# Who forms the first products, how wide the routing-table products are, and where the expert rows are added, in a three-stage fp32 kernel

**Profiler page.** How to read it: one execution, slowest core, us unless ns; L and a number is a source line. 1 busy time by engine, 2 the same in 40 slices (tenths; PEclk the granted TensorE clock), 3 DMA queues, 4 the chain that set the end, 5 groups by cost and what they waited for, 6 DMA issues and landing times.

```text
span 716.0 us, 14067 instructions
## 1 busy us (share of the span) xinstructions
PE 693.3 (97%) x5011; PEld 597.8 (83%) x5011; DVE 446.7 (62%) x622; ACT 289.2 (40%) x529; POOL 168.6 (24%) x202
## 2 busy tenths in 40 slices
PE   5989898999999999999999999999999999999998
PEld 4777787779999999988888888888888888888886
DVE  6999999976788888887564334433443443344332
ACT  1324243431655555565544333433333342334332
POOL 9644444313466666630000000000000000000000
PEclk9999999997999999999999999999999999999999
DMA  8988887154466665644332100400040031001001
GB/s 338 358 295 308 295 296 286 68 206 150 148 226 237 224 237 216 222 146 147 107 70 68 21 0 0 88 0 0 0 88 0 0 72 16 0 0 44 1 1 44
DMA packets 56383, 89.93 MB, mean 126 GB/s; under 512 B 35427, under 2 KB 42271, under 8 KB 51109
## 3 DMA queue, kind: packets, MB, share of 16 engines
q1 hardware_dynamic: 46304, 74.03, 31.2%
q10 hardware_dynamic: 7236, 9.67, 3.8%
q0 software_dynamic: 2816, 5.88, 2.4%
HBM read 73.07 MB, written 17.32 MB: 126 GB/s over the span
## 4 chain that ended last, share of the span: by engine, by line
PE 83%; DVE 10%; issue 4%; POOL 1%; ACT 1%; ACTq 0%; DVEq 0%; POOLq 0%
PE psum L1210 24%; PE psum L1212 24%; PE psum L1211 24%; PE psum L1117 3%; DVE attention L648 3%; DVE attention L667 2%; DVE attention L684 2%; DVE attention L675 1%; PE psum L1174 1%; PE psum L1066 1%; PE psum L1145 1%; PE psum L1206 1%; PE psum L1129 1%; PE psum L1076 1%; PE psum L1047 1%
## 5 line engine op out<-in xcount | busy, mean ns | idle before, releaser
L867 DVE SCALAR_TENSOR_TENSOR last<-last,psum 128x512 f32<-128x512 f32 x96 | 66.0, 688 | 145.1 <-ACT last L1008 145.1
L1008 ACT ACTIVATE last<-psum,three 128x512 f32<-128x512 f32 x96 | 66.2, 689 | 151.2 <-PE psum L1212 151.2
L1210 PE MATMUL psum<-xT_hi,wm_hi 128*128 128x512 f32 x288 | 112.1, 389 | 1.0 <-DVE xT_lo L852 1.0
L1212 PE MATMUL psum<-xT_hi,wm_lo 128*128 128x512 f32 x288 | 112.0, 389 | 0.0
L1211 PE MATMUL psum<-xT_lo,wm_hi 128*128 128x512 f32 x288 | 112.0, 389 | 0.0
L1210 PE MATMUL psum<-g_hi,wm_hi 128*128 128x512 f32 x288 | 112.0, 389 | 0.0
L1211 PE MATMUL psum<-g_lo,wm_hi 128*128 128x512 f32 x288 | 112.0, 389 | 0.0
L1212 PE MATMUL psum<-g_hi,wm_lo 128*128 128x512 f32 x288 | 112.0, 389 | 0.0
L871 DVE TENSOR_TENSOR g_lo<-last,g_hi 128x512 fp32r<-128x512 f32 x96 | 66.5, 693 | 67.3 <-ACT g_hi L1011 67.3
L1011 ACT CAST g_hi<-last 128x512 fp32r<-128x512 f32 x96 | 59.7, 622 | 75.2 <-DVE last L867 75.2
L1210 PEld LDWEIGHTS psum<-xT_hi,wm_hi 128*128 128x128 f32 x288 | 54.1, 188 | 12.8 <-issue 1.6
(11 more groups left out here) (160 smaller groups left out, 1183.7 us busy)
## 6 DMA issues: line engine op xcount, KB each, us to landing
experts<-w_in_dram SPq DMA_DIRECT2D x17, 1536.0 KB, 6.8
attention<-wrkv_dram SPq DMA_DIRECT2D x24, 1024.0 KB, 7.2
attention<-wrkv_dram SPq DMA_DIRECT2D x24, 260.0 KB, 4.1
last<-wm_in_dram SPq DMA_DIRECT2D x16, 384.0 KB, 3.2
xa_dram<-attention ACTq DMA_DIRECT2D x24, 192.0 KB, 2.6
xb_dram<-attention ACTq DMA_DIRECT2D x24, 192.0 KB, 3.2
x_in<-xb_dram SPq DMA_DIRECT2D x60, 64.0 KB, 2.3
out_dram<-last SPq DMA_DIRECT2D x5, 768.0 KB, 3.8
```

The source lines that it names most:

```text
L867: nc.vector.scalar_tensor_tensor(out=g6[i], in0=rel[i], scalar=6.0, in1=FP[i], op0=ALU.min, op1=ALU.mult).then_inc(g6_done, 1)
L1008: nc.scalar.activation(rel[i], FP[i], ACT.Relu, bias=three[:, 0:1]).then_inc(rel_done, 1)
L1210: pe.matmul(dst, a_hi, b_hi, start=first, stop=False)
L1212: return pe.matmul(dst, a_lo, b_hi, start=False, stop=last)
```

**Old kernel.**

| | us |
|---|---|
| median of 3 runs (lowest, highest) | 718.29 (718.0, 719.11) |
| the profiled execution's own time | 718.06 |
| its span in the trace | 716.0 |
| TensorE busy in the span | 693.3 (97%) |
| VectorE busy | 446.7 (62%) |
| ScalarE busy | 289.2 (40%) |
| GpSimd busy | 168.6 (24%) |

**Reference program.**

```python
for t in range(S):                       # B, H, S, D = 4, 8, 768, 48
    cur = np.einsum('bhd,bhe->bhde', u[None] * kt, vt)
    y[:, :, t] = np.einsum('bhd,bhde->bhe', rt, state + cur)
    state = wt[:, :, :, None] * state + np.einsum('bhd,bhe->bhde', kt, vt)
...
do_compute = x @ w_skip > 0              # N, D, E, F = 3072, 384, 8, 1024
xc = x[do_compute]
logits = xc @ w_gate
e_idx = np.argmax(logits, axis=1)
gate_w = probs[np.arange(len(xc)), e_idx]          # softmax of the logits
h = np.maximum(xc[mask] @ w1[e], 0.0)              # per expert e, mask = (e_idx == e)
y[mask] = gate_w[mask, None] * (h @ w2[e])
out[do_compute] = xc + y
...
h = x @ w_in                             # 384 -> 2048
g = h * np.clip(h + 3.0, 0.0, 6.0) / 6.0
return g @ w_out                         # 2048 -> 384
```

**Modification.**

- Attention's start: VectorE instead of GpSimd forms the first chunk's product of rows and keys; ScalarE instead of VectorE spreads the bonus vector over columns.
- Tables: each of the 48 products that make the two tables takes its values repeated, 64 times 4 columns for TAB0 and 5 times 44 columns for TAB, instead of 4 and 44 columns; the idle products between the chunks of TAB0 are gone.
- Expert loop: for all tiles but the last, VectorE forms gate times product plus row in one instruction, where VectorE made the product and GpSimd the sum; the one-hot matrix of the last tile's positions is formed once and not in each tile; ScalarE keeps the next tile's rows before it splits the next first weights, not after.
- The hand-over to the dense layer: the twelve one-hot products that add the last tile run by thirds of the 384 columns, each third signalled when its four products are done, where they ran by parts with all three signals at the end.

```diff
--- before.py
+++ after.py
@@ -201,8 +201,8 @@
         RANK = psum[:, 0, 0:E * UNITS]
         COUNT = psum[:, 1, 0:E]
         GATE = psum[0:UNITS, 3, 0:P]
-        TAB0 = psum[:, 6, 0:FIRST]
-        TAB = psum[:, 7, 0:COLS]
+        TAB0 = psum[:, 6, :]
+        TAB = psum[:, 7, :]
         routing = phase
 
 
@@ -313,6 +313,7 @@
         turns = sem("turns")
         pe_turns = sem("pe_turns")
         sp_turns = sem("sp_turns")
+        dve_turns = sem("dve_turns")
         gx_done = sem("gx_done")
         xgh_done = sem("xgh_done")
         xgl_done = sem("xgl_done")
@@ -532,7 +533,6 @@
                 if more >= 2:
                     scaled(*after(*after(b, c)))
 
-            whole(0, 0)
             scaled(0, 0)
             whole(0, 1)
             scaled(0, 1)
@@ -595,8 +595,7 @@
 
             def sums(t):
                 for i in range(SB):
-                    ready(pool, delta_done, t * SB + i)
-                    pool.sem_inc(turns, 1)
+                    ready(pool, delta_done, i)
                     at = bass.ds((t % 2) * SB + i, 1)
                     nc.gpsimd.tensor_tensor(yg[:, i:i + 1, :], delta[:, i:i + 1, :], x_keep[:, at, 0:DM], ALU.add).then_inc(yg_done, 1)
 
@@ -620,7 +619,6 @@
                 pool.sem_inc(turns, 1)
                 gather([x[:] for x in from_col])
                 gather_gates([x[:] for x in from_col])
-                sums(t)
                 scatter(t)
             places(last)
             pool.wait_ge(cols_done, last * (2 * SB) + SB)
@@ -703,10 +701,10 @@
 
             decays(0, 0)
             leading(0, 0)
+            loaded(dve, 0, 0)
+            nc.vector.tensor_tensor(rk[0], r_raw[0], k_raw[0], ALU.mult).then_inc(rk_done, 1)
+            keys(0, 0)
             decays(0, 1)
-            dve.wait_ge(u_in_s, 16)
-            nc.vector.tensor_copy(u_sum, u_d.rearrange("p (a o) -> p a o", o=1).to_broadcast([P, PAIRS, HP2])).then_inc(u_sum_done, 1)
-            keys(0, 0)
             leading(0, 1)
             keys(0, 1)
             diagonal(0, 0)
@@ -784,7 +782,7 @@
             link(nc.vector.tensor_scalar(gate, gate, 1e-9, None, ALU.add))
             link(nc.vector.reciprocal(gate, gate), gate_done)
             dve.wait_ge(tab0_done, 1)
-            link(nc.vector.tensor_scalar(idx_first[:], TAB0, float(N), None, ALU.add), tables0)
+            link(nc.vector.tensor_scalar(idx_first[:], TAB0[:, 0:FIRST], float(N), None, ALU.add), tables0)
             half = UNITS // 2
             for i in (0, half):
                 u = slice(i, i + half)
@@ -809,10 +807,9 @@
 
             w1_part(0)
             dve.wait_ge(tab_done, 1)
-            nc.vector.tensor_scalar(idx_tab[:], TAB, float(N), None, ALU.add).then_inc(tables, 1)
+            nc.vector.tensor_scalar(idx_tab[:], TAB[:, 0:COLS], float(N), None, ALU.add).then_inc(tables, 1)
             x_part(0)
-            tiles = tiles_used(dve)
-            with dve.Fori(0, tiles) as t:
+            def tile(t):
                 for i in range(QH):
                     blk = slice(HB * i, HB * i + HB)
                     ready(dve, w2h_done, t * QH + i)
@@ -824,17 +821,29 @@
                                                    op0=ALU.max, op1=ALU.subtract).then_inc(hl_done, 1)
                 x_part(t + 1)
                 w1_part(t + 1)
-                dve.wait_ge(cols_done, t * (2 * SB) + SB)
-                for i in range(SB):
-                    nc.vector.tensor_tensor(in_group[:, i, :], to_col[i][:].bitcast(I32).to_broadcast([P, GT]), iota_p[:],
-                                            ALU.is_equal).then_inc(group_done, 1)
                 ready(dve, keep_done, t)
-                ready(dve, yg_done, t * SB + (-1))
+
+            def gate_of(t, i):
+                return x_keep[:, bass.ds((t % 2) * SB + i, 1), DM:DM + 1].rearrange("p o n -> p (o n)")
+
+            last = ahead_of_last(dve)
+            with dve.Fori(0, last) as t:
+                tile(t)
+                dve.wait_ge(sc_out, t * (16 * SB) + 16)
                 for i in range(SB):
                     ready(dve, gy_done, t * SB + i)
-                    nc.vector.tensor_scalar(delta[:, i, :], GY[i],
-                                            x_keep[:, bass.ds((t % 2) * SB + i, 1), DM:DM + 1].rearrange("p o n -> p (o n)"),
-                                            None, ALU.mult).then_inc(delta_done, 1)
+                    rows = x_keep[:, bass.ds((t % 2) * SB + i, 1), 0:DM].rearrange("p o n -> p (o n)")
+                    nc.vector.scalar_tensor_tensor(out=yg[:, i, :], in0=GY[i], scalar=gate_of(t, i), in1=rows,
+                                                   op0=ALU.mult, op1=ALU.add).then_inc(yg_done, 1)
+            tile(last)
+            dve.wait_ge(cols_done, last * (2 * SB) + SB)
+            dve.sem_inc(dve_turns, 1)
+            for i in range(SB):
+                nc.vector.tensor_tensor(in_group[:, i, :], to_col[i][:].bitcast(I32).to_broadcast([P, GT]), iota_p[:],
+                                        ALU.is_equal).then_inc(group_done, 1)
+            for i in range(SB):
+                ready(dve, gy_done, last * SB + i)
+                nc.vector.tensor_scalar(delta[:, i, :], GY[i], gate_of(last, i), None, ALU.mult).then_inc(delta_done, 1)
 
             for i in range(SB):
                 dve.wait_ge(dhi_done, i + 1)
@@ -901,6 +910,8 @@
             act.dma_start(u_d, u_in[:, :]).then_inc(u_in_s, 16)
             act.wait_ge(w_in[0], 16)
             act.dma_start(ew, wg_in[:, :, :]).then_inc(ew_in, 16)
+            act.wait_ge(u_in_s, 16)
+            nc.scalar.copy(u_sum, u_d.rearrange("p (a o) -> p a o", o=1).to_broadcast([P, PAIRS, HP2])).then_inc(u_sum_done, 1)
             act.wait_ge(consts, CONSTS)
             act.wait_ge(ew_in, 16)
             for q in range(2):
@@ -982,12 +993,12 @@
                     ready(act, hp_done, t * QH + i)
                     nc.scalar.activation(h_hi[:, blk, :].rearrange("p k t -> p (k t)"), HP[i], ACT.Relu).then_inc(hh_done, 1)
                 x_part(t + 1)
-                w1_part(t + 1)
                 free(act, yg_done, t * SB + (SB - 1), SB)
                 for i in range(SB):
                     act.wait_ge(xg_in[i], t * 16 + 2 * 16)
                 act.wait_ge(gate_in, t * (16 * SB) + 2 * 16 * SB)
                 keep(t + 1)
+                w1_part(t + 1)
 
             def split_x(g, at, turned):
                 for k in range(KD):
@@ -1025,7 +1036,7 @@
 
 
             for i in range(SB):
-                ready(act, delta_done, tiles * SB + (i - SB))
+                ready(act, delta_done, i)
                 nc.scalar.copy(d_hi[:, i, :], delta[:, i, :]).then_inc(dhi_done, 1)
             ready(act, w1l_done, tiles * KD + (KD - 1))
             split_block(0)
@@ -1171,12 +1182,14 @@
             fill(3)
 
             def piece(dst, v, i):
-                return pe.matmul(dst, pos_oh[:, i, :], v[:, i, :], start=(i == 0), stop=(i == UNITS - 1))
+
+                times = BANK // 2 // v.shape[2]
+                wide = v[:, i:i + 1, :].to_broadcast([P, times, v.shape[2]])
+                return pe.matmul(dst[:, 0:times * v.shape[2]].rearrange("p (r c) -> p r c", r=times), pos_oh[:, i, :], wide,
+                                 start=(i == 0), stop=(i == UNITS - 1))
 
             for i in range(UNITS):
                 if i % CH == 0:
-                    if i:
-                        fill(1)
                     pe.wait_ge(pos_done, i // CH + 1)
                 ins = piece(TAB0, val_first, i)
             ins.then_inc(tab0_done, 1)
@@ -1231,7 +1244,7 @@
                         ins.then_inc(hp_done, 1)
                 transpose_g(t + 1)
                 for i in range(SB):
-                    free(pe, delta_done, t * SB + i, SB)
+                    free(pe, yg_done, t * SB + i, SB)
                     c = slice(i * P, (i + 1) * P)
                     for f in range(K1):
                         if i == 0 and f % HB == 0:
@@ -1283,17 +1296,15 @@
                 for i in range(GT // P):
                     pe.matmul(TP_FIRST[k][:, i * P:(i + 1) * P], x_in[:, i, k * P:(k + 1) * P], ident[:], is_transpose=True,
                               start=(i == 0), stop=False, skip_group_check=True)
-            pe.wait_ge(group_done, tiles * SB)
-            pe.sem_inc(pe_turns, 1)
-            for part, split_done in ((d_hi, dhi_done), (d_lo, dlo_done)):
-                for i in range(SB):
-                    pe.wait_ge(split_done, i + 1)
-                    final = part is d_lo and i == SB - 1
-                    for k in range(KD):
+            pe.wait_ge(group_done, SB)
+            for k in range(KD):
+                for part, split_done in ((d_hi, dhi_done), (d_lo, dlo_done)):
+                    for i in range(SB):
+                        if k == 0:
+                            pe.wait_ge(split_done, i + 1)
                         ins = pe.matmul(TP_FIRST[k], part[:, i, k * P:(k + 1) * P], in_group[:, i, :], start=False,
```

(5 more changed lines are left out.)

**Effect.** The kernel now needs 0.61% less time.

| | before | after |
|---|---|---|
| median of 7 runs, us (lowest, highest) | 718.69 (718.0, 721.17) | 714.63 (714.21, 715.3) |
| span of the profiled execution, us | 716.0 | 712.9 |
| routing's first instruction on the logits, us | 153.70 | 153.16 |
| first expert tile starts, us | 179.07 | 174.65 |
| transposes in the last tile, us | 306.85 | 303.99 |

The ratio is 0.9939, with a 95% interval of 0.9926 to 0.9953: 4.06 us faster. The profiled execution of before lies at the low end of its runs, so the two traces differ by only 3.1 us.

A forecast was written before the change was run, and what follows sets the result against it. TensorE runs almost without a gap from the first expert tile, so only work or waits before it and the hand-over can shrink: 718.3 - 2.0 (tables) - 1.0 (hand-over) = 715.3 us, range 713.0 to 717.5.

The forecast's parts named there:

- Wide products keep TensorE at its higher clock: Table stage: wide products keep TensorE working at 2.4 GHz; 24 products cost 2.7 us, 2.2 less, and fills 1.4 less.
- 3.6 us at the first tile, of which 2.0 arrive: Tables: first tile starts 3.6 us earlier, but the second tile's rows wait for the gate gather, so 2.0 counts.
- The row sums moved to VectorE are off the path, 0: Expert loop: moving the row sums to VectorE changes nothing on the path, 0 us.
- The hand-over by thirds, 1.0 us: Hand-over to the dense layer: the first third's split overlaps the other eight one-hot products, 1.0 us less.
- Attention's start, 0: Attention's start: earlier products from VectorE find TensorE still busy with warm-ups and first transposes, so 0 us.
- The way to a slower time: Second tile: gate gather lands late by some 5 us beside a load, time near 720; slower was given 0.05.

**Why the prediction was right, and which of its steps were not.**

The forecast was 715.3 us (713.0 to 717.5), faster; 714.63 was measured. **The main cause is a pair: wide table products let the first expert tile start 4.4 us earlier (179.07 to 174.65 us), and the new expert loop is what lets that early start reach the end.** With the pair alone the kernel took 715.56 us, where the kernel before took 719.73 on the same chip. On another chip, where the kernel before took 719.41, wide tables on the old loop took 721.48 and the new loop (with the smaller parts) on narrow tables 717.59.

That the sum came so close is partly luck. It had 2.0 us from the tables, 1.0 from the hand-over and nothing from attention, 3.0 in all; the two traces have 2.32, 0.29 and 0.54, 3.15 in all. The medians differ by 4.06, in part because the traced execution of the kernel before was at the low end of its runs.

- *Wide products keep TensorE at its higher clock: right.* The granted clock from 165.9 us to the first tile is 1.00, the 2.4 GHz level, where it was 0.52 to 0.56 from 166.4 to 177.3 us, and the second table's 24 products take 2.96 us on the timeline where they took 5.29. Made narrow again, they ran at 0.50. With only the first table narrow, the clock was 0.52 behind it and 0.86 during the wide second one, and the kernel took 715.12 us: here the clock fell behind the products of 4 columns and came back during wide ones. The idle products between the chunks of the first table came back with the narrow ones each time; they were not tried apart.
- *3.6 us at the first tile, of which 2.0 arrive: right in kind.* Between routing's start and the first tile 3.88 us was gained (4.42 less the 0.54 that attention's end was earlier). The forecast had 3.6, worked out from the clock, and put what arrives at 2.0 without working it out; 2.32 arrived. The other 1.56 us was lost at the second tile, whose rows are gathered only after the first tile's gates have landed. The cause is the 1.5 MB load of the next weights, issued while those gates are fetched: with that load held back until the gates were there, the first tile's rows were kept at 175.29 us instead of 179.03 and the kernel took 713.15 us.
- *The row sums moved to VectorE are off the path, 0: this step failed.* It read the old loop from a trace in which the loop happens to fit: the scatter was issued 1.75 us ahead of the load of the second weights and landed in time. An earlier first tile moves the load to 0.27 us behind the scatter, and in the later tiles to 1.17 us ahead of it. GpSimd then waits 5.5 to 6.2 us for the scatter in six of seven tiles, where it waited up to 1.8, and columns, gather and sums stand behind that wait in one chain of 17.7 to 18.2 us for a tile that TensorE does in 17.07. The proof is one wait: with wide tables on the old loop, holding that load back until the scatter had landed took the time from 721.48 us, 0.45% above the kernel before on the same chip, to 715.63, 0.51% below it on another. In the new loop GpSimd has no sums to do, and its second scatter is issued 4.7 to 5.3 us ahead of that load; GpSimd waits 1.7 to 3.3 us for it, 4.3 for the last, and behind the second tile TensorE does not wait for rows. So on wide tables the new loop was worth some 6 us (721.48 to 715.56, on two chips) and not 0. VectorE also no longer waits for the columns in each tile, and rows are kept and gathered earlier. Which of these three is needed was not tried one by one.
- *The hand-over by thirds, 1.0 us: mis-sized.* The forecast let the first third's split overlap the other products and counted the whole of that overlap. In the trace of the kernel after it gave 0.29: from the first transposes of the hand-over to the dense layer 4.99 us instead of 5.28 (312.83 to 317.82, against 315.70 to 320.98). The one-hot products left the chain, and the load and split of the dense layer's first weights took their place; that load landed at 314.64 us, and VectorE's half of the split took 1.50 us, where the same instruction took 0.96 before. In the three other traces with the thirds the load was in time, the split took 0.96 us, and the dense layer started 4.34 to 4.37 us behind the transposes, some 0.9 us sooner, as forecast. But TensorE then waited for the splits that followed: from the transposes to the end of the span these three kernels took 399.9 to 400.0 us, the kernel after 400.1, and the four with products by parts 400.3 to 400.4. So 0.3 to 0.4 us of the 1.0 reaches the end, and about 0.2 in the kernel after's trace. Why the split is sometimes long was not tried. In all eight traces it took 0.96 us where it began ahead of GpSimd's last sums, and 1.50 to 1.78 where the sums had begun first.
- *Attention's start, 0: not settled, and at most small.* Attention's end came 0.54 us earlier in this trace. Over four traces with this part routing began at 152.92 to 153.89 us, over four without it at 153.69 to 153.76. The mean gain is about 0.4 us, but the spread with the part is 1 us.
- *The way to a slower time*, a second tile waiting for weights because its gates land late, did not come: ScalarE waited 0.95 us for those gates, and TensorE waited for no weights in the expert loop.

The Trainium skill, in "DMA: Bandwidth & Descriptors" (Queues, rings and completion order), says that each DMA engine takes turns between the queues it has work for, packet by packet. How many packets of the load come between those of a gather of 4-byte gates, no run here shows; the rows could be kept 3.74 us sooner without the load beside it, so taking turns did not keep that cost small.

The Trainium skill, in "TensorE: Matmul & The Clock Gate" (Part 1), says that the number of slow products at a kernel's start varies from run to run. The traces fit this, though the granted clock reads 1.00 there: in four kernels with the same code at the start, the twenty warm-ups took 3.85 to 4.64 us. The twenty warm-ups and four transposes end at 13.00 us in the kernel before and 12.23 in the kernel after, with only 0.11 us between their starts (7.51 and 7.40), which is one more reason not to credit attention's 0.54 us to the change.

**What to carry to other kernels.**

A part that is off the path in one trace is off it for that timing only. When a change brings a stage forward, look at every large load and every small transfer of the next stage, ask which will now be issued within a microsecond of each other, and who waits for the small one; here one wait that kept a 1.5 MB load behind a scatter took a kernel from 721.48 to 715.63 us. And where TensorE does tiny products between two dense stages, try widening them by repeating their columns: here it cost nothing that shows and kept the clock for what followed.

**What was not expected of the hardware.**

- A 1.5 MB load issued within 0.3 us of a small indirect transfer held its landing up: GpSimd waited 6.23 us for a scatter instead of 1.71, and rows that wait for gates were kept 3.74 us later.
- Repeating 4 columns 64 times costs TensorE little: 3.54 us for 24 products of 256 columns, where VectorE, which makes their other operand, needs 3.56 us. The second table's 24 products of 220 columns at the higher clock (2.96 us) are faster than 24 of 44 columns at the lower (5.29 us).
- The kernel before is itself sensitive: 27 runs on one chip spread from 715.65 to 722.92 us, while the kernel with the load behind the gates spread from 712.9 to 713.74. The spread goes with the clock. Of 42 runs of the kernel before on two chips, 15 of the 16 with a mean granted clock of 0.995 to 0.998 took 720.9 to 722.4 us, and 24 of the 26 with 0.988 to 0.993 took 717.7 to 719.7: the higher clock goes with the longer time. With the new loop on narrow tables it is the other way, from 718.3 us at 0.990 down to 714.91 at 0.997. That fits the collision, now without an edit: narrow products do not bring the clock down in every run, and where it stays up the old loop is the slower. None of the runs with the higher clock was traced, so this is not shown.
